# Moving the streamed tiles of the up, down and output products to 32 bytes past a multiple of 64

### What does this kernel compute?

```python
xread = softmax(scale * x @ state.T) @ state
sread = softmax(scale * state @ x.T) @ x
x = concatenate([xread, sread], axis=2)          # as 4608 rows x 512
h = x @ w_in                                     # dense layer, "up"
x = maximum(0.01 * h, h) @ w_out                 # "down"
e_idx = argmax(x @ w_gate, axis=1)               # one expert for each row
for e in range(8):                               # up, then output product
    out[e_idx == e] = gate * eom * (maximum(x[mask] @ w1[e], 0) @ w2[e])
```

### What does the change do?

Only offsets in SBUF change. `aT`, `win`, `wout`, and the `w2` tiles of both expert buffers move to 32 bytes past a multiple of 64. `v` and the `w1` tiles stay at multiples of 64; for that the four tiles of the second expert buffer change places (`w2` ahead of `w1`). `win`, which the small products that make `v` stream, moves with its neighbours. Everything behind the arena moves by 64 bytes, so it keeps its place within 64 bytes; `xgT`, `hT`, `gT`, `sr` and `wch` keep theirs too. No instruction is added or removed.

```diff
         v_lo = [at(f"v_lo{n}", [P, 2, VW], f32r) for n in range(2)]
+        cursor[0] += 32
         aT_hi = [at(f"aT_hi{n}", [P, 2, S], f32r) for n in range(2)]
         aT_lo = [at(f"aT_lo{n}", [P, 2, S], f32r) for n in range(2)]
         win = at("win", [P, DC, FF1], fp32)
         wout_hi = at("wout_hi", [P, F1, DM], f32r)
         wout_lo = at("wout_lo", [P, F1, DM], f32r)
-        after_arena = cursor[0]
         cursor[0] = arena
-        w1_hi, w1_lo, w2_hi, w2_lo = [], [], [], []
-        for s in range(2):
-            w1_hi.append(at(f"w1_hi{s}", [P, DC, FF2], f32r))
-            w1_lo.append(at(f"w1_lo{s}", [P, DC, FF2], f32r))
-            w2_hi.append(at(f"w2_hi{s}", [P, F2, DM], f32r))
-            w2_lo.append(at(f"w2_lo{s}", [P, F2, DM], f32r))
-        assert cursor[0] == after_arena
+        w1_hi, w1_lo = [at("w1_hi0", [P, DC, FF2], f32r)], [at("w1_lo0", [P, DC, FF2], f32r)]
+        cursor[0] += 32
+        w2_hi = [at("w2_hi0", [P, F2, DM], f32r)]
+        w2_lo = [at("w2_lo0", [P, F2, DM], f32r)]
+        w2_hi.append(at("w2_hi1", [P, F2, DM], f32r))
+        w2_lo.append(at("w2_lo1", [P, F2, DM], f32r))
+        cursor[0] += 32
+        w1_hi.append(at("w1_hi1", [P, DC, FF2], f32r))
+        w1_lo.append(at("w1_lo1", [P, DC, FF2], f32r))
```

### What did one profiled run look like?

How to read it: one execution, slowest core, us unless ns; L and a number is a source line. 1 busy time by engine, 2 the same in 40 slices (tenths; PEclk the granted TensorE clock), 3 DMA queues, 4 the chain that set the end, 5 groups by cost and what they waited for, 6 DMA issues and landing times.

```text
span 1122.9 us, 18052 instructions
## 1 busy us (share of the span) xinstructions
PE 1102.5 (98%) x6514; PEld 895.3 (80%) x6515; DVE 621.9 (55%) x1370; ACT 401.1 (36%) x752; POOL 201.8 (18%) x297
## 2 busy tenths in 40 slices
PE   6999999999999999999999999999999999999997
PEld 3777777777777777777777889989998989888895
DVE  7684573764854854845744576744343336476342
ACT  4444334434434433443343355232221124154121
POOL 1000020020020020110110303522232232333231
PEclk9999999999999999999999999999999999999999
DMA  9496296493791890930130301367111122645110
GB/s 341 152 302 210 94 292 185 147 313 111 199 313 59 257 306 19 313 97 1 39 75 1 132 2 39 108 179 196 47 49 45 47 66 65 188 91 142 40 53 25
DMA packets 73009, 149.87 MB, mean 133 GB/s; under 512 B 11231, under 2 KB 12511, under 8 KB 72928
## 3 DMA queue, kind: packets, MB, share of 16 engines
q1 hardware_dynamic: 59696, 115.34, 35.3%
q0 software_dynamic: 13248, 33.71, 9.9%
HBM read 131.11 MB, written 92.01 MB: 199 GB/s over the span
## 4 chain that ended last, share of the span: by engine, by line
PE 90%; DVE 4%; DMA 3%; issue 1%; ACT 1%; POOL 0%; SPq 0%; DVEq 0%; POOLq 0%; ACTq 0%
PE bank L513 28%; PE bank L515 27%; PE bank L514 27%; PE bank L546 3%; PE bank L564 1%; DMA raw<-w_dram 1%; PE bank L580 1%; PE bank L588 1%; DMA y_buf<-w_out_dram 1%; DMA win<-w_in_dram 1%; PE bank L524 1%; PE bank L553 1%; DVE w_lo L1341 1%; PE bank L796 0%; PE bank L595 0%
## 5 line engine op out<-in xcount | busy, mean ns | idle before, releaser
L513 PE MATMUL bank<-wout_lo,gT_hi 128*128 128x512 f32 x544 | 215.1, 395 | 0.2 <-DVE gT_lo L1208 0.2
L515 PE MATMUL bank<-wout_hi,gT_hi 128*128 128x512 f32 x544 | 212.2, 390 | 0.0
L514 PE MATMUL bank<-wout_hi,gT_lo 128*128 128x512 f32 x544 | 212.0, 390 | 0.0
L1198 DVE TENSOR_TENSOR g_buf<-g_buf,bank 128x512 f32<-128x512 f32 (+1 forms) x144 | 94.2, 654 | 109.9 <-ACT g_buf L938 109.8
L513 PE MATMUL bank<-xgT_lo,w_hi 128*128 128x256 f32 x512 | 144.6, 282 | 1.1 <-DVE w_lo L1341 0.5
L515 PE MATMUL bank<-xgT_hi,w_hi 128*128 128x256 f32 x512 | 143.8, 281 | 0.0
L514 PE MATMUL bank<-xgT_hi,w_lo 128*128 128x256 f32 x512 | 143.8, 281 | 0.0
L938 ACT ACTIVATE g_buf<-bank 128x512 f32<-128x512 f32 (+1 forms) x144 | 82.5, 573 | 152.8 <-PE bank L515 151.3
L406 POOL DMA_INDIRECT rows_dram<-y_buf,row_i x34 | 36.2, 1066 | 543.3 <-DVE row_i L1298 535.7
L1208 DVE TENSOR_TENSOR gT_lo<-g_buf,gT_hi 128x512 fp32r<-128x512 f32 (+1 forms) x144 | 95.2, 661 | 65.0 <-ACT gT_hi L946 63.4
L946 ACT CAST gT_hi<-g_buf 128x512 fp32r<-128x512 f32 (+1 forms) x144 | 86.0, 597 | 124.4 <-DVE g_buf L1198 124.3
(11 more groups left out here) (219 smaller groups left out, 1730.8 us busy)
## 6 DMA issues: line engine op xcount, KB each, us to landing
rows_dram<-x_in_dram SPq DMA_DIRECT2D x17, 4128.0 KB, 25.2
xq<-rows_dram POOLq DMA_DIRECT2D x88, 128.0 KB, 2.8
raw<-w_dram SPq DMA_DIRECT2D x20, 512.0 KB, 7.7
raw<-w_dram SPq DMA_DIRECT2D x10, 1024.0 KB, 11.1
X<-x_in_dram SPq DMA_DIRECT2D x8, 1024.0 KB, 12.0
XT<-xT_in_dram SPq DMA_DIRECT2D x7, 1024.0 KB, 5.6
win<-w_in_dram SPq DMA_DIRECT2D x4, 1024.0 KB, 13.0
y_buf<-w_out_dram POOLq DMA_DIRECT2D x6, 512.0 KB, 6.6
```

Of the source, the lines that this page charges most:

```text
L513: pe.matmul(o, l_hi, r_lo, start=first, stop=False)
L514: pe.matmul(o, l_lo, r_hi, start=False, stop=False)
L515: return pe.matmul(o, l_hi, r_hi, start=False, stop=last)
L1198: dve.tensor_tensor(g_buf[:, n, 0:w], g_buf[:, n, 0:w], up_b[n][:, 0:w], ALU.max).then_inc(g_ready, 1)
```

### How long did it take before?

| | |
|---|---|
| time, median of 3 runs | 1125.02 us (1124.67 to 1125.7) |
| span of the profiled execution | 1122.9 us |
| TensorE matmul (PE) busy | 1102.5 us, 98% |
| TensorE weight load (PEld) busy | 895.3 us, 80% |
| VectorE, ScalarE, GpSimd busy | 55%, 36%, 18% |
| mean granted TensorE clock | 0.998 |
| mean weight load for `gT`, `hT` and `w` | 188 ns each |

### Did it help?

New time over old: 1.0101, so slower.

The changed kernel takes 1136.51 us (median of 4 runs, 1136.44 to 1136.62) against 1125.36 us beside it: a ratio of 1.0101, 95% interval 1.0089 to 1.0113. It is slower by 11.2 us.

The account below looks back on a forecast made before the run. The prediction took TensorE to bound the kernel in every stage touched. From 1125.0 us it took 6.6 us for 3282 matmuls at 2 ns each, nothing for win, about 1118.4; it predicted 1118.5 us, range 1111 to 1125.5.

Parts of the forecast that it names:

- Bound by TensorE, nothing added: Whole kernel: TensorE busy 98% of the span, 90% of the chain; no work added, so matmul changes go nearly whole into the end.
- The order is the same in both comparisons: Matmul pace: streamed tile off, weights on quickest, the reverse slowest; 281 against 283 ns (256 columns), 390 against 395 (512).
- 2 ns gained on each of 3282 matmuls, -6.6 us: Down, up and output products: the quickest pattern saves 2 ns per matmul, 6.6 us; 13 us if gain grows with columns.
- The expert up product has the pattern already: Expert up product: already has the streamed tile off and weights on, so no gain was counted there.
- The strongest way to the other side: Same 3282 matmuls: 390 ns already the floor, writes into off tiles cost 1 ns each, 1128.3 us; slower given chance 0.08.

### Why was the prediction wrong?

The change was forecast to save 6.6 us and cost 11.2 us. The main cause of the slowdown: in the kernel before, the tile that is loaded as weights and the tile that streams stood at equal offsets within 512 bytes in the dense up, down and output products (512 columns), and a long run of such matmuls settles to one start every 226.7 ns. The change put them 32 bytes apart; in the down and output products the settled step all but disappears, and the mean distance goes from 228 to 233 ns. With both tiles moved by the same 32 bytes the kernel took 1123.2 us, and with the loaded tiles alone moved 1135.5 us, so the distance between the two does it and not the 32 bytes.

- **Bound by TensorE, nothing added.** Right. The change added no instruction, and PE stayed busy 98% of the span; 13.5 us more of its busy time came out as 12.0 us of the profiled span, and as 11.2 us between the medians.
- **"The order is the same in both comparisons": the streamed tile 32 bytes past a multiple of 64 and the loaded one at a multiple is the quickest.** This is the step that failed. It joined a row at 256 columns (281 against 283 ns) with a row at 512 columns (390 against 395 ns) as if they were two points of one order. What decided in both was whether the two tiles stood alike. Alike is slower at 256 columns and quicker at 512: with the expert rows (xgT) brought to stand like the weights (w1), the 256-column matmuls went from 281 to 283 ns and the 512-column ones from 395 to 392 ns in the same run. The row at 395 ns (the one-tile steps, where xgT is loaded and w1 streams) was the warning: it was the only one of these products at 512 columns whose tiles did not stand alike. The 390 ns was no clean figure either, since the dense up product, alike as well, stood at 393. And moving the other tile of a pair instead (loaded tiles 32 off, streamed ones on) gives the same 395 ns and 1135.5 us.
- **2 ns gained on each of 3282 matmuls, -6.6 us.** The sign was wrong and the size too small. Measured: +5.0 ns for each of the 1632 matmuls of the down product, +5.4 for the 888 of the output product, +2.5 for the 762 of the dense up product, together +14.9 us. The dense up product had less to lose: it mostly comes six matmuls at a time, and only 30% of its distances had been settled.
- **The expert up product has the pattern already.** It was left at nothing in the sum and gained 1.2 us (281 to 279 ns in its third matmul). Its streamed tile had stood 32 bytes short of the loaded one; the move of 64 bytes behind the arena put it 32 bytes past, for the first expert buffer. With that move alone the same matmuls also took 279 ns.
- **"Everything behind the arena keeps its place within 64 bytes", so it need not be priced.** The description of the change said so and the sum took it over. Sixty-four bytes do count: with those 64 bytes left free and no other edit, the kernel took 1134.4 us, 9.3 us more than the 1125.1 us beside it, and the down and output products went to 395 ns from it alone. In the change itself it is no cost on top: in the down and output products it only turns a distance of 32 bytes one way into 32 bytes the other way, and both are slow (with the loaded tiles alone moved the distance was the other way, and these matmuls took 395 ns and the kernel 1135.5 us).
- **The strongest way to the other side**, 1128.3 us by 390 ns being the floor and writes into moved tiles costing 1 ns. Right in that 390 ns was the best state of these matmuls. Wrong in that the 283 ns came from something else in its stage: it comes from the tiles standing alike, for when they were brought to do so in the expert up product, its matmuls took 283 ns too, and its loads 192. And no writer is slower: VectorE is busy for 622.3 us against 621.9, ScalarE for 400.3 against 401.1.

The Trainium skill, in "TensorE: Matmul & The Clock Gate", section "Step-by-step: what each phase is for", says that TensorE has two independent read ports into SBUF and that loading the next weights does not take read bandwidth from the running matmul. No run here measures that bandwidth. What the runs do show is that the distance between the loaded and the streamed tile moves the recorded duration of a 512-column matmul between 390 and 395 ns, so the place of the loaded tile matters to the pace of the matmuls. Where in the path this arises is not shown.

Left open: whether the likeness has to hold within 256 bytes or 512 (32, 64 and 128 apart were slow, 256 apart was not tried). More than 512 is ruled out by the kernel before: the 128-column tiles of gT that are loaded for the same row of wout lie 512 bytes from one to the next, and from the twelfth long matmul behind a short one 799 of the 810 distances in the down product are settled, whichever tile it is. Open too is whether the absolute place plays a part beside the distance, and what in the engine makes the step settle.

### What carries over to other kernels?

Where a kernel is bound by matmuls that each load new weights, look at the distance between the loaded and the streamed tile, within 512 bytes, before either one's own alignment; here equal offsets were worth 5 ns for each matmul at 512 columns and cost about 2 ns at 256. Two rows that differ in the length of the stream are not one comparison: make the comparison at the length that is to be changed. Read the starts as well as the durations, where matmuls overlap. And a padding that "only" shifts what lies behind it is a change of its own; here 64 bytes of it, alone, cost 0.8%.

### What did the runs show of the hardware that was not expected?

- A run of 512-column fp32r matmuls with new weights each settles to 226 or 227 ns from start to start when the loaded and the streamed tile stand at equal offsets within 512 bytes (70 to 84% of the distances in the down and output products), and takes about ten matmuls to do so after short ones. At 32, 64 and 128 bytes apart hardly any distance is 226 or 227 ns; most lie between 229 and 241 ns, at a mean of about 233.
- At 256 columns the size and the sign of the offset between the two tiles matter. In nearly every full step of the expert up product the mean time from start to start is 119.9 ns with equal offsets, 118.3 ns with the streamed tile 32 bytes short of the loaded one, and 116.7 ns with it 32 bytes past in the kernel where only 64 bytes were left free (in the changed kernel such steps mostly stand at 117.8). With it 96 bytes past, the mean is 120.1 ns, so unequal is not always quicker. The weight loads last 192 ns with equal offsets and 188 ns at 32 bytes apart.
- With the dense, down and output tiles all 32 bytes off, the kernel took 1123.2 us, 0.16% less than before (interval of the ratio 0.9974 to 0.9993). It keeps the settled step at 512 columns, and one of the two expert buffers has its streamed tile 32 bytes past the loaded one, not short of it, where the 256-column matmuls start every 116.7 ns.
- The small matmuls that stream win went from 615 to 628 ns in the changed kernel, but also to 630 in the run that moved only xgT, so the row says nothing of win's own offset.
